# Second matrix of a dense layer as three fp32r products instead of one fp32 product

### Which function is being tuned?

```python
for t in range(S):
    y[:, :, t] = np.einsum('bhd,bhde->bhe', rt, state)
    Sa = np.einsum('bhde,bhe->bhd', state, at)
    state = state * wt[:, :, None, :] - np.einsum('bhd,bhe->bhde', Sa, bt) + np.einsum('bhd,bhe->bhde', vt, kt)
...
h = x @ w_in                      # x: 3072 x 320, w_in: 320 x 2048
g = np.maximum(0.01 * h, h)
x2 = g @ w_out                    # w_out: 2048 x 320
...
out[mask] = gate_w[mask, None] * (np.maximum(x2[mask] @ w1[e], 0.0) @ w2[e])   # e: argmax of x2 @ w_gate
```

### What was edited?

The second matrix is kept as a high and a low part in fp32r, and so is the output of the leaky ReLU; each product of `down` becomes three. ScalarE makes the high part of the left operand (`high`), VectorE subtracts to get the low part (`low`). To make room, `y2` and `x2T` share the buffer `uT`, `gn` shares `yn`, `ti` and `reset` are smaller. Both matrices are loaded at the start in 11 parts through two staging buffers and split by ScalarE and GpSimd. The orders of issue of TensorE, ScalarE and VectorE change, and the store of `td` goes ahead of that of `wd` with a semaphore of its own.

```diff
-                    mm = nc.tensor.matmul(ps[:, OO + s, 0:DM], hT[:, i % 2, h, s * P:s * P + P],
-                                          wout[:, 2 * i + h, :], start=(i == 0 and h == 0),
-                                          stop=(i == NS - 1 and h == 1))
+                    for x, y in PASSES:
+                        mm = nc.tensor.matmul(ps[:, OO + s, 0:DM], hT[y][:, i % 2, h, s * P:s * P + P],
+                                              wout[x][:, 2 * i + h, :], start=(i == 0 and h == 0 and (x, y) == PASSES[0]),
+                                              stop=(i == NS - 1 and h == 1 and (x, y) == PASSES[-1]))
...
         def raw(act, m, i):
             act.wait_ge(h_made, NS * m + i + 1)
             if NS * m + i >= 2:
+                act.wait_ge(hT_out, NS * m + i - 1)
+            nc.scalar.copy(hraw[:, i % 2], ps[:, HH:HH + 2, 0:2 * P]).then_inc(h_raw, 1)
+
+        def high(act, m, i):
+            act.wait_ge(h_leaky, NS * m + i + 1)
+            if NS * m + i >= 2:
                 act.wait_ge(h_used, NS * m + i - 1)
-            nc.scalar.copy(hT[:, i % 2], ps[:, HH:HH + 2, 0:2 * P]).then_inc(h_raw, 1)
+            nc.scalar.copy(hT[0][:, i % 2], hraw[:, i % 2]).then_inc(h_high, 1)
...
+        def low(dve, m, i):
+            dve.wait_ge(h_high, NS * m + i + 1)
+            if NS * m + i >= 2:
+                dve.wait_ge(h_used, NS * m + i - 1)
+            nc.vector.tensor_tensor(hT[1][:, i % 2], hraw[:, i % 2], hT[0][:, i % 2].bitcast(F32),
+                                    ALU.subtract).then_inc(hT_out, 1)
...
+            def part_low(c):
+                raw_, place = staged(c)
+                pool.wait_ge(w_high, c + 1)
+                nc.gpsimd.tensor_tensor(place(1), raw_, place(0).bitcast(F32), ALU.subtract).then_inc(w_low, 1)
...
# TensorE, chunk loop
                 apply(n)
                 if dense:
-                    down(pe, m, 4)
+                    down(pe, m, 3)
...
                     up(pe, n, 1)
-                    down(pe, n, 0)
                     up(pe, n, 2)
                     join_y1(p)
-                    down(pe, n, 1)
+                    down(pe, n, 0)
                     join_t32(p)
                     up(pe, n, 3)
                     join_x32(p)
-                    down(pe, n, 2)
+                    down(pe, n, 1)
                     join_y2(p)
                     up(pe, n, 4)
                     join_x64(p)
-                    down(pe, n, 3)
+                    down(pe, n, 2)
...
# ScalarE
             def from_blocks(p):
-                act.wait_ge(w_stored, 32 * p + 32)
-                for j in range(3):
+                act.wait_ge(t_stored, 16 * p + 16)
+                for j in (0, 2, 1):
...
+            def two_parts(c):
+                part_high(c)
+                if c + 2 < len(parts):
+                    load_part(c + 2)
+                if c + 1 < len(parts):
+                    part_high(c + 1)
+                    if c + 3 < len(parts):
+                        load_part(c + 3)
...
                     raw(act, n, 1)
+                    high(act, n, 0)
+                    raw(act, n, 2)
                     from_blocks(p)
-                    raw(act, n, 2)
+                    high(act, n, 1)
                     raw(act, n, 3)
+                    high(act, n, 2)
...
# VectorE
                 if dense:
                     leaky(dve, m, 5)
+                    low(dve, m, 4)
                 if more:
                     a_in(p)
...
# last chunk, TensorE
             up(pe, last, 0)
-            for i in range(1, NS):
+            up(pe, last, 1)
+            for i in range(2, NS):
                 up(pe, last, i)
-                down(pe, last, i - 1)
+                down(pe, last, i - 2)
```

More of the change, by code:

```diff
@@ L76, in fused @@
         glast = sb("glast", [P, 2, PR])
-        reset = sb("reset", [P, PR, C + 1])
-        gn = sb("gn", [P, 2, 8, D])
+        reset = sb("reset", [P, 4, C + 1])
         lt = sb("lt", [P, 2, 2, 8, C])
@@ L81, in fused @@
         xf = sb("xf", [P, PR, C])
-        ti = sb("ti", [P, PR, C])
+        ti = sb("ti", [P, PR, 2 * SUB])
         t32 = sb("t32", [P, PR, 2 * SUB])
         y1 = sb("y1", [P, PR, C])
-        y2 = sb("y2", [P, PR, 2 * SUB])
         u0 = sb("u0", [P, PR, D])
@@ L95, in fused @@
         sign = sb("csign", [P, 2])
+        y2 = uT[:, :, 0:2 * SUB]
+        gn = yn[:].rearrange("p (q o) e -> p o q e", o=2)
         pm = bk[:].rearrange("p (y o q) t -> p y o q t", y=2, o=2)
@@ L100, in fused, with staged @@
         wrest = [fb("wrest_high", [P, F1 // 2], F32R), fb("wrest_low", [P, F1 // 2], F32R)]
-        wout = fb("wout", [P, NF, DM])
+        wout = [fb("wout_high", [P, NF, DM], F32R), fb("wout_low", [P, NF, DM], F32R)]
         wgate = fb("wgate", [P, 3, E])
-        raw_win = wout[:].rearrange("p f n -> p (f n)")[:, 0:2 * F1].rearrange("p (j f) -> p j f", j=2)
-        raw_rest = wout[:].rearrange("p f n -> p (f n)")[:, 2 * F1:2 * F1 + F1 // 2]
         xT = [fb("xT_high", [P, 3, 2 * P], F32R), fb("xT_low", [P, 3, 2 * P], F32R)]
-        hT = fb("hT", [P, 2, 2, 2 * P])
+        hraw = fb("hraw", [P, 2, 2, 2 * P])
+        hT = [fb("hT_high", [P, 2, 2, 2 * P], F32R), fb("hT_low", [P, 2, 2, 2 * P], F32R)]
         x2 = fb("x2", [P, 2, DM])
-        x2T = fb("x2T", [P, 3, 2 * P])
+        x2T = {m: uT[:].rearrange("p i t -> p (i t)")[:, 0:6 * P].rearrange("p (j t) -> p j t", j=3) for m in range(NCH - 1)}
+        FO = 3
+        parts = [("in", j, 1024 * h) for j in range(2) for h in range(2)] + [("rest", 0, 0)]
+        parts += [("out", f, min(FO, NF - f)) for f in range(0, NF, FO)]
+        stages = (hraw[:].rearrange("p k h t -> p (k h t)"), uT[:].rearrange("p i t -> p (i t)"))
+        landed = [sum(32 if kind == "rest" else 16 for kind, _, _ in parts[c % 2:c + 1:2]) for c in range(len(parts))]
+        def staged(c):
+            kind, i, n = parts[c]
+            stage = stages[c % 2]
+            if kind == "in":
+                return stage, lambda x: win[x][:, i, n:n + 1024]
+            if kind == "rest":
+                return stage, lambda x: wrest[x][:]
+            return (stage[:, 0:n * DM].rearrange("p (f n) -> p f n", n=DM), lambda x: wout[x][:, i:i + n, :])
         most = fb("most", [P, 1])
@@ L137, in fused @@
         init, zeroed, padded = sem("init"), sem("zeroed"), sem("padded")
[L138 to L141, removed]
+        pads, ti_loaded, t_stored = sem("pads"), sem("ti_loaded"), sem("t_stored")
+        w_part = [sem("w_part_even"), sem("w_part_odd")]
+        gate_in, w_high, w_low = sem("gate_in"), sem("w_high"), sem("w_low")
+        h_raw, h_leaky, h_high = sem("h_raw"), sem("h_leaky"), sem("h_high")
         x_made, x_high, x_ready = sem("x_made"), sem("x_high"), sem("x_ready")
@@ L189, in up @@
             if m == 0 and i == 0:
-                pe.wait_ge(w_split, 3)
+                pe.wait_ge(w_low, 5)
             if i == 0:
@@ L209, in down @@
             if i == 0:
-                pe.wait_ge(wout_in, 16)
+                pe.wait_ge(w_low, len(parts))
                 if m:
@@ L233, in gate @@
                 for j, kn in enumerate((P, P, K3)):
-                    mm = nc.tensor.matmul(ps[:, OO + 1, 2 * P + s * E:2 * P + s * E + E], x2T[0:kn, j, s * P:s * P + P],
+                    mm = nc.tensor.matmul(ps[:, OO + 1, 2 * P + s * E:2 * P + s * E + E], x2T[m][0:kn, j, s * P:s * P + P],
                                           wgate[0:kn, j, :], start=(j == 0), stop=(j == 2))
@@ L254, in x2T_in @@
                 act.wait_ge(lg_made, m)
-            nc.scalar.copy(x2T[:, 0:2, :].rearrange("p j t -> p (j t)"), ps[:, OO, :])
-            nc.scalar.copy(x2T[0:K3, 2, :], ps[0:K3, OO + 1, 0:2 * P]).then_inc(x2T_out, 1)
+            if m < NCH - 1:
+                act.wait_ge(p_made, 2 * m + 4)
+            nc.scalar.copy(x2T[m][:, 0:2, :].rearrange("p j t -> p (j t)"), ps[:, OO, :])
+            nc.scalar.copy(x2T[m][0:K3, 2, :], ps[0:K3, OO + 1, 0:2 * P]).then_inc(x2T_out, 1)
         def gate_in_(act, m):
@@ L264, in leaky @@
             dve.wait_ge(h_raw, NS * m + i + 1)
-            h = hT[:, i % 2]
-            nc.vector.scalar_tensor_tensor(out=hT[:, i % 2], in0=h, scalar=SLOPE, in1=h, op0=ALU.mult,
-                                           op1=ALU.max).then_inc(hT_out, 1)
+            h = hraw[:, i % 2]
+            nc.vector.scalar_tensor_tensor(out=hraw[:, i % 2], in0=h, scalar=SLOPE, in1=h, op0=ALU.mult,
+                                           op1=ALU.max).then_inc(h_leaky, 1)
+        def low(dve, m, i):
[4 more added lines that the diff above has]
+                                    ALU.subtract).then_inc(hT_out, 1)
         def store(sp, m):
@@ L289, in to_blocks @@
                 if p:
-                    sp.wait_ge(w_stored, 32 * p)
+                    sp.wait_ge(t_stored, 16 * p)
                 sp.dma_start(la[:].rearrange("p s t -> p (s t)"),
@@ L300, in from_blocks @@
```

(140 more changed lines are left out.)

### What did one profiled run look like?

The page is one execution under the profiler, slowest core; times in us unless marked ns, Lnnn a source line. Parts: engine busy times, 40 slices in busy tenths (PEclk is TensorE's granted clock), DMA queues, the critical chain, the costliest instruction groups (busy, mean ns, idle before and its releaser), DMA issues. The chain is left out here.

```text
span 1255.5 us, 42659 instructions
## 1 busy us (share of the span) xinstructions
PE 1156.2 (92%) x19313; PEld 857.2 (68%) x19313; DVE 631.6 (50%) x995; ACT 324.5 (26%) x492; POOL 200.1 (16%) x224
## 2 busy tenths in 40 slices
PE   3489999999999999999999999999946999999996
PEld 2477887878888888888887888887732444444443
DVE  5576564654647565655555564522153444444441
ACT  1223131312213131312212131211102333333331
POOL 6111020111111020111111010100001222222221
PEclk8669999999999999999998999998957999999998
DMA  8416022232324032232423031203772101001100
GB/s 162 73 34 142 8 59 39 51 52 43 60 36 66 7 70 29 54 48 43 60 43 59 6 59 20 52 10 125 232 264 93 33 29 34 32 32 34 36 25 5
DMA packets 107097, 74.12 MB, mean 59 GB/s; under 512 B 76446, under 2 KB 96929, under 8 KB 106658
## 3 DMA queue, kind: packets, MB, share of 16 engines
q0 software_dynamic: 11136, 32.13, 13.8%
q1 hardware_dynamic: 72418, 32.79, 10.1%
q10 hardware_dynamic: 23360, 6.44, 2.5%
HBM read 58.73 MB, written 13.24 MB: 57 GB/s over the span
## 5 line engine op out<-in xcount | busy, mean ns | idle before, releaser
L215 PE MATMUL cps<-wout,hT 128*128 128x320 f32 x768 | 235.8, 451 | 0.0
L215 PEld LDWEIGHTS cps<-wout,hT 128*128 128x128 f32 x768 | 140.0, 192 | 54.4 <-issue 2.2
L266 DVE SCALAR_TENSOR_TENSOR hT<-hT 128x512 f32<-128x512 f32 x96 | 66.4, 692 | 165.1 <-ACT hT L242 164.8
L242 ACT COPY hT<-cps 128x512 f32<-128x512 f32 x96 | 56.3, 586 | 332.1 <-PE cps L203 332.1
L1674 PE MATMUL ey_ps<-w,ehT 128*64 x448 | 126.9, 437 | 2.1 <-DVE ew2b L1759 2.1
L1676 PE MATMUL ey_ps<-ew2b,ehT 128*64 128x320 f32 x448 | 126.9, 437 | 0.0
L199 PE MATMUL cps<-xT_high,win_high 128*128 128x256 f32 x384 | 120.7, 314 | 1.2 <-ACT hT L242 0.7
L199 PE MATMUL cps<-xT_high,win_low 128*128 128x256 f32 x384 | 108.6, 283 | 0.0
L199 PE MATMUL cps<-xT_low,win_high 128*128 128x256 f32 x384 | 108.5, 283 | 0.0
L1674 PEld LDWEIGHTS ey_ps<-w,ehT 128*64 128x64 f32 x448 | 61.9, 138 | 67.9 <-issue 19.6
L1651 PE MATMUL eh_ps<-w,exT 128*64 x224 | 102.9, 602 | 0.0
(11 more groups left out here) (215 smaller groups left out, 2076.6 us busy)
## 6 DMA issues: line engine op xcount, KB each, us to landing
w<-in_moe_w SPq DMA_DIRECT2D x8, 1280.0 KB, 14.6
w<-in_moe_w SPq DMA_DIRECT2D x8, 1024.0 KB, 12.1
wa<-in_w POOLq DMA_DIRECT2D x12, 320.0 KB, 7.5
wa<-in_a POOLq DMA_DIRECT2D x12, 320.0 KB, 8.0
bk<-in_b POOLq DMA_DIRECT2D x24, 160.0 KB, 4.6
bk<-in_k POOLq DMA_DIRECT2D x24, 160.0 KB, 5.0
rv<-in_r POOLq DMA_DIRECT2D x24, 160.0 KB, 4.5
rv<-in_v POOLq DMA_DIRECT2D x24, 160.0 KB, 4.8
```

What stands on the lines that cost most here:

```text
L215: mm = nc.tensor.matmul(ps[:, OO + s, 0:DM], hT[:, i % 2, h, s * P:s * P + P], wout[:, 2 * i + h, :], start=(i == 0 and h == 0), stop=(i = ...
L242: nc.scalar.copy(hT[:, i % 2], ps[:, HH:HH + 2, 0:2 * P]).then_inc(h_raw, 1)
L266: nc.vector.scalar_tensor_tensor(out=hT[:, i % 2], in0=h, scalar=SLOPE, in1=h, op0=ALU.mult, op1=ALU.max).then_inc(hT_out, 1)
```

### How long did it take before?

| | |
|---|---|
| median of 3 runs | 1251.97 us |
| profiled execution: time, span | 1257.22 us, 1255.5 us |
| TensorE busy, share of the span | 1156.2 us, 92% |
| VectorE busy | 631.6 us, 50% |
| ScalarE busy | 324.5 us, 26% |
| from 700 to 760 us: TensorE, VectorE, ScalarE busy | 58.98, 34.23, 15.35 us |
| granted TensorE clock, from 700 to 760 us | 1.00 |
| `leaky` on VectorE, 128x512 | 96 times, mean 692 ns |
| `raw` on ScalarE, 128x512 | 96 times, mean 586 ns |
| TensorE's wait of `join_y1` for the DMA of `ti` | 17.8 us in 10 waits, the longest 10.8 us |

### Did it help?

New time over old: 1.0496, so slower.

The changed kernel takes 1315.44 us (median of 4 runs, 1310.05 to 1319.58), beside 1252.14 us for the kernel before on the same chip. The ratio is 1.0496, with a 95% interval of 1.0448 to 1.0543: slower by 5%.

A forecast was written before the change was run, and what follows sets the result against it. The prediction took TensorE to bound the kernel where the change acts. Its terms, -48 for the products, +56 for the waits, +4 for the subtraction and +3 for the prologue, gave +15 us: 1267 us, range 1235 to 1297.

The forecast's parts named there:

- TensorE bounds the loop: Where the change acts, TensorE was taken as the bound: busy for 58.98 of 60 us from 700 to 760 us.
- The wait for the loads: Ahead of join_y1 5 us become idle, and up(2) waits about 0.7 us for raw(1): 56 us over 11 chunks.
- The saving of the products: Each down on TensorE falls from about 2.36 to about 1.85 us, saving 0.5 us on each of 96: 48 us.
- The prologue: Before the loop, staged weights on ScalarE and GpSimd may hold it up, while splitting leaves chunk 0: 3 us, uncertain.
- VectorE's subtraction ahead of `a_in`: In the chunk loop, this one of VectorE's 96 subtractions delays apply_turned, some 0.4 us a chunk: 4 us.
- The strongest way to the other side: Down shrinks by 0.6 us, and 3 us a chunk of the 5 us wait was hidden: about 1230 us; faster 0.24.

### Why was the prediction right about the direction and wrong about the size?

The forecast was 1267 us, 15 us slower, with 1297 us as the upper bound; measured were 1315.44 us.

**Main cause.** After the change ScalarE issues the six loads that `join_y1` needs only when up(2) has ended, and TensorE has nothing else to do: it idles 4.45 us a chunk, and then works at a granted clock of 0.50, for 6.33 us in the chunk read. With the issue of these loads in the loop moved to SyncE, and nothing else, the changed kernel took 1254.86 us, equal to the kernel before (ratio 0.9992, 0.9975 to 1.0008), where it has a ratio of 1.0496 without that. And with the loads moved to that late place alone, the kernel before went from 1258.29 to 1320.28 us (one run).

**TensorE bounds the loop: right.** A chunk grew by 4.3 us, from 70.6 to 74.9 us. TensorE's own terms give 4.0 us of that: +3.7 for the wait for the loads, +0.7 for the wait of up(2), +2.6 for the low clock, +0.2 for a wait for VectorE, and -3.3 for eight cheaper downs.

**The wait for the loads: right in place, nearly right in size.** The step was that the loads fall behind raw(2), ScalarE's copy after up(2), and the 5 us from issue to landing lie open, and that up(2) waits about 0.7 us for raw(1); together 56 us. Measured: 4.45 us and 0.68 us a chunk; over 11 chunks the wait for the loads grew from 7.0 to 48.1 us, and up(2) waited some 7.5 us, in all 49 us.

**The low clock: left out, the step that failed.** The wait was priced as idle time alone, and the clock behind it was put at nothing. The trace of the kernel before held a price. In its loop `join_y1` once waits 1.75 us, and `join_y1`, `down` and `join_t32` behind that run at a granted clock of 0.53:

```profile
677.84 1.94 PE L488 MATMUL cps<-ti,lt 64*64 64x32 f32 x64 [1.75 <-DMA ti<-td_dram]
679.70 4.63 PE L215 MATMUL cps<-wout,hT 128*128 128x320 f32 x8
...
685.05 0.39 PE L199 MATMUL cps<-xT_high,win_high 128*128 128x256 f32 x1
```

They take 7.21 us there, and 4.07 us at full clock (536.09 to 540.16), 3.1 us more. When the wait of the changed kernel was filled with matmuls that nobody reads, the same three pieces behind it took 3.69 us and not 6.33, and the kernel took 1288.34 us. That is 29 us by this chunk (11 x 2.64), 27 by the times and 34 by the ratios to the kernel before. The Trainium skill, "TensorE: Matmul & The Clock Gate", section "Terms", prices time at half clock at half its length; for 6.33 us that is an estimate of 3.2 us, and the measured 2.64 us decides.

**The saving of the products: right in sign, too large.** The step put a `down` at 2.36 us before and 1.85 us after, 48 us in all. Measured after: twelve products follow each other every 0.146 us, as scaled from 256 columns, but the whole `down` takes 1.95 us. That leaves 0.4 us each, 39 us in 96.

**The prologue: mis-sized.** It was put at 3 us, uncertain. The first `join_y1` starts 18.5 us later, at 74.22 us. With the second matrix neither loaded nor split at the start, it started at 60.63 us, and the kernel took 1298.68 us. The term left out the round of a part: a copy of about 1 us on ScalarE, a subtraction of 2.2 to 2.4 us on GpSimd, and only then the next load into that buffer. A round takes some 3.7 us, and eight of the eleven parts stand ahead of the loads of `ti` in ScalarE's program order.

**VectorE's subtraction ahead of `a_in`: small, as forecast.** TensorE waits 0.22 us a chunk for VectorE there, 2 us in all; forecast was 0.4 us a chunk, 4 us.

The sum as measured: -39 for the products, +49 for the two waits, +29 for the clock, +18.5 in the prologue, +2 for the subtraction, together some +60, of +62.3 in the spans. The term for the clock is the least certain one, from 27 to 34 us. Against the forecast of +15 the clock adds 29 us and the prologue 15.5; the products saved 9 us less than forecast, and the waits cost 7 us less. The direction came out right because the term for the waits alone outweighs the saving.

The strongest way to the other side, that most of the wait would be hidden, did not happen: in the changed order TensorE has no matmul between up(2) and `join_y1`, and the loads leave 4.45 us of it open.

### What carries over to other kernels?

A DMA issue is an instruction in its engine's program order: what stands ahead of it, and what that waits for, is part of the time to landing. Before moving one, ask what the consumer has left to do between the new issue and the landing. And price a new idle stretch of TensorE of some microseconds twice: once as idle time, and once as the work behind it at half clock, with the duration of a matmul from a stretch of the trace where the clock is low.

A faster product is worth what the loop around it lets through. Here 0.4 us on each of 96 downs was real (a chunk of 68.9 us instead of 70.6 with the loads issued elsewhere), and a prologue that is 18.8 us longer gave it back.

### What did the runs show of the hardware?

The clock fell behind shorter waits too. In the changed kernel with the loads issued ahead of raw(1), TensorE idled 2.05 us before up(2), and up(2) ran at a granted clock of 0.53 over 3.65 us. Of the eleven such waits of that kernel's loop the eight of 2.05 to 3.58 us had a low clock behind them, and the three of 1.88 to 1.90 us had a full one. But in the kernel before the clock fell behind waits of 1.56 and 1.75 us (185.50 and 677.84 us), so in these rows the length of a wait alone does not decide. After the 0.68 us waits ahead of up(2) in the changed kernel the matmuls kept their distance of 0.117 us.

The issue of six small loads of 16 KB took ScalarE's queue 2.8 us (582.16 to 584.97), more than the median 1.9 us from issue to landing of one of them. The Trainium skill, "DMA: Bandwidth & Descriptors", section "Issuing engines are not separate DMA queues", says that issuing from several engines saves only the issue time, and that this is usually small beside the transfer. Here it was not small: with the six issues ahead of raw(1), up(2) waited 2.05 us. Moving them to SyncE gained more than issue time, as the loads then no longer stood behind raw(2): the kernel went from 1315.44 to 1254.86 us.

GpSimd's subtraction of 128x1024 elements took 2.35 us, where VectorE's of 128x512 took 0.69 us. Eight subtractions by GpSimd, of 128x1024 or 128x960, stood ahead of the first loads of `ti`.
